# Top-k attention, routed MoE and gated MLP on one core: four chunks of one batch in place of two halves

### Which function is being tuned?

```python
# q, k, v: 4 batches, 8 heads, 576 rows, 64 columns, float32
scores = (q @ k.T) / 8
kth = 32nd largest of each row
attn = softmax(where(scores >= kth, scores, -1e9))
x = (attn @ v)  -> (2304 tokens, 512)
# routed MoE: 8 experts, w1 512x1024, w2 1024x512
do = x @ w_skip > 0                     # only these tokens are computed
e = argmax(x @ w_gate); g = max prob of softmax
x[do] += g * (relu(x[do] @ w1[e]) @ w2[e])
# gated MLP, 512 -> 1536 -> 512
out = (silu(x @ w_gate2) * (x @ w_val)) @ w_out
```

### Which lines change?

Four chunks, one batch each (576 tokens, 5 token tiles of which the last has 64 rows), take the place of two halves. A head pair is nine windows (four of each head, and one that holds the last 64 rows of both), so a chunk has 36. Each chunk's MoE and gated MLP run beside the next chunk's 36 windows on a fixed schedule: routing in windows 1 to 3, experts in windows 6 to 21 (two windows each), late experts and gather in 22, adds and turns in 23 and 24, units from 25 on, two to a window. The down product of a chunk runs beside the following chunk's windows. The last chunk's MoE has no attention beside it. Expert tiles hold 64 tokens; the second expert product is made in two halves of 256 columns on the two halves of the array. Expert weights go through a ring of five 1 MB buffers. The gated weights are split during chunk 0's attention and stored to DRAM as high and low parts, which each chunk loads; the split output weights stay in SBUF.

```diff
-HALVES = 2
-TOK = B * S // HALVES
-NT = TOK // P
+CH = B
+TOK = S
+NT = (TOK + P - 1) // P
...
-XS = 96
+XS = 64
...
-TB = 3
-NB = TOK // TB
+NB = TOK // 2
+UNITS = 2 * FC
...
+RING = 5
...
+W_ROUTE, W_RANKS, W_SCATTER, W_TURN, W_EXP = 1, 2, 3, 5, 6
+W_LATE = W_EXP + 2 * NE
+W_ADD, W_X, W_GATE = W_LATE + 1, W_LATE + 2, W_LATE + 3
+DOWN_AT = (3, 4, 5, 9, 12, 15, 18, W_LATE, W_ADD, W_X)
...
 # SyncE
+            def split_store(s):
+                par = s % 2
+                sp.wait_ge(split_lo, s + 1)
+                sp.dma_start(whd[s], wh[par][:, :, :, :].rearrange("p a b c -> p (a b c)").bitcast(F32)).then_inc(split_out[par], 16)
+                sp.dma_start(wld[s], wl[par][:, :, :, :].rearrange("p a b c -> p (a b c)").bitcast(F32)).then_inc(split_out[par], 16)
...
+            def expert_w(m, k):
+                q, j, r = sems[m], k // 4, k % 2
+                if k >= RING:
+                    used(q, k - RING)
+                src = first_half(w1e[j], r) if k % 4 < 2 else second_half(w2e[j], r)
+                sp.dma_start(half(k % RING), src).then_inc(q["e_w"][k % RING], 16)
...
+            def gv(m, fc):
+                par = fc % 2
+                if fc < 2:
+                    sp.wait_ge(x2_ready, NT * (m + 1))
+                else:
+                    sp.wait_ge(v_ready, UNITS * m + 2 * fc - 2)
+                sp.dma_start(wh[par][:, :, :, :].rearrange("p a b c -> p (a b c)").bitcast(F32), whd[fc]).then_inc(w_in[par], 16)
+                sp.dma_start(wl[par][:, :, :, :].rearrange("p a b c -> p (a b c)").bitcast(F32), wld[fc]).then_inc(w_in[par], 16)
...
 # TensorE
                 for m in range(EC // 2):
-                    f = s * (EC // 2) + m
-                    last = nc.tensor.matmul(pC[0:XS, :], hT[s][:, m, :], second_weights(q)[par][:, f, :], start=f == 0, stop=f == EC - 1)
+                for i in range(EC // 2):
+                    f = r * (EC // 2) + i
+                    for g in range(2):
+                        last = nc.tensor.matmul(pC[64 * g:64 * g + 64, 0:DM // 2], hT[:, f, :], weights[:, i, g * (DM // 2):(g + 1) * (DM // 2)],
+                                                start=f == 0, stop=f == EC - 1)
...
+            def beside(c, w):
+                m = c - 1
+                if w == 0 and m:
+                    unit(m - 1, UNITS - 2)
+                    unit(m - 1, UNITS - 1)
+                if w == W_ROUTE:
+                    router_tiles(m)
+                if W_EXP <= w < W_LATE:
+                    j, second = (w - W_EXP) // 2, (w - W_EXP) % 2
+                    if second:
+                        expert_second(m, j)
+                        if j + 1 < NE:
+                            turn_tokens(m, j + 1, (j + 1) // 2, (j + 1) % 2)
+                    else:
+                        expert_first(m, j)
+                if w == W_X:
+                    for t in range(3):
+                        turn_x(m, t)
+                if m and down_part(w) is not None:
+                    down(m - 1, down_part(w))
+                if w == W_LATE:
+                    late_experts(m)
+                if w >= W_GATE:
+                    unit(m, 2 * (w - W_GATE))
+                    unit(m, 2 * (w - W_GATE) + 1)
...
+            for c in range(CH + 1):
+                for w in range(WIN):
+                    n = c * WIN + w
+                    if n + 4 < N:
+                        scores(n + 4)
+                    if n < N:
+                        turn_probs(n)
+                    if c:
+                        beside(c, w)
+                    if n < N:
+                        attend(n)
+                    if c:
+                        after(c, w)
```

More of the change, by code:

```diff
@@ L59, in wait, with rows, build @@
         eng.wait_ge(sem, n)
-def before(n):
-    return 0 if isinstance(n, int) and n < 2 else n - 1
-def build(nc, qx, kx, vx, w9, w1, w2, wg, wv, wo, cst, out):
+def rows(t):
+    return LAST if t == NT - 1 else P
+def build(nc, qx, kx, vx, w9, w1, w2, wg, wv, wo, cst, tri, out):
     ctx = ExitStack()
@@ L142, in build @@
-        end1.close()
-        with ExitStack() as r:
-            a32 = sb("a32", [P, FC, TOK], F32, r)
-            with ExitStack() as r2:
[L146 to L159, removed]
+        r_ej = sb("r_ej", [P, XT, NE])
@@ new lines, in build @@
+        with ExitStack() as r:
+            tri2 = sb("tri2", [P, 2 * P], F32, r)
+        e4 = sb("e4", [P, HW])
+        with ExitStack() as r:
+            xh = sb("xh", [P, DC, TOK], F32R, r)
+            xl = sb("xl", [P, DC, TOK], F32R, r)
+            with ExitStack() as r2:
+                yg = [sb(f"yg{t}", [P, DM], F32, r2) for t in range(NT)]
+            wh = [sb(f"wh{i}", [P, 2, DC, P], F32R, r) for i in range(2)]
+            wl = [sb(f"wl{i}", [P, 2, DC, P], F32R, r) for i in range(2)]
+            th = [sb(f"th{i}", [P, NB], F32, r) for i in range(2)]
@@ new lines, in build @@
+        shifted = sem("shifted")
+        dve_step = sem("dve_step")
+        exp8 = sem("exp8")
+        assigned = sem("assigned")
+        ranks_ready = sem("ranks_ready")
+        slots_ready = sem("slots_ready")
+        tab_ready = sem("tab_ready")
+        scattered = sem("scattered")
+        gathered = [sem(f"gathered{t}") for t in range(NT)]
+        x2_ready = sem("x2_ready")
+        x2_T = sem("x2_T")
+        xh_ready = sem("xh_ready")
+        xl_ready = sem("xl_ready")
+        w_in = [sem(f"w_in{i}") for i in range(2)]
@@ new lines, in build @@
+        g_ready = sem("g_ready")
+        v_ready = sem("v_ready")
+        tanh_ready = sem("tanh_ready")
+        g_used = sem("g_used")
+        a_ready = sem("a_ready")
+        a_hi = sem("a_hi")
+        a_lo = sem("a_lo")
+        o_ready = sem("o_ready")
+        o_copied = sem("o_copied")
+        out_st = [sem(f"out_st{i}") for i in range(2)]
+        names = "e_T e_Tc e_h e_hc e_y e_yc l_w1 l_w2".split()
+        sems = [{n: sem(f"{n}_{m}") for n in names} | {n: [sem(f"{n}{i}_{m}") for i in range(2)] for n in ("e_xt", "e_ys")}
+                | {"e_w": [sem(f"e_w{i}_{m}") for i in range(RING)]} for m in range(CH)]
@@ L229, in experts_stored, with half, late_count @@
[L229 to L235, removed]
+        def half(k):
+            return eb[k][:, :].rearrange("p (c f) -> p c f", f=DM)
+        LATE_FIRST, LATE_SECOND = (2, 3), (4, 0)
+        def late_count(eng, m):
+            eng.wait_ge(tab_ready, m + 1)
+            return eng.value_load(tabs[m][0:1, XT:XT + 1], min_val=0, max_val=XT)
@@ L261, in load_second, with raw @@
[L261 to L267, removed]
+            def raw(s):
+                par = s % 2
+                wait(sp, split_lo, s - 1)
+                if s < FC:
+                    for n, w in enumerate((wg, wv)):
+                        sp.dma_start(wr[par][:, n, :, :], w.rearrange("(c p) f -> p c f", p=P)[:, :, s * P:(s + 1) * P]).then_inc(raw_in[par], 16)
+                else:
+                    f = 2 * (s - FC)
+                    sp.dma_start(wr[par][:, :, :, :].rearrange("p a b c -> p (a b c)").rearrange("p (f d) -> p f d", d=DM),
+                                 wo.rearrange("(c p) d -> p c d", p=P)[:, f:f + 2, :]).then_inc(raw_in[par], 32)
@@ L291, in gv_start @@
[L291 to L301, removed]
-            def store(hf, t, par):
-                sp.wait_ge(sems[hf]["o_copied"], t + 1)
-                sp.dma_start(out[ds(hf * TOK + t * P, P), :], osb[par][:, :]).then_inc(sems[hf]["out_st"][par], 16)
@@ L308, in _ @@
-            head(0, 0, 0, None)
-            head(0, 1, 1, None)
[L310 to L314, removed]
-            q = sems[0]
-            sp.wait_ge(scratch_zeroed, 48)
-            sp.wait_ge(q["tab_ready"], 1)
-            sp.wait_ge(q["scattered"], 16 * NT)
-            for j in range(4):
-                expert(q, j, j // 2, j % 2)
-            head1(2)
@@ L356, in _ @@
-            region_free(sp)
-            expert(q, 0, 0, 0, weights=False)
-            expert(q, 1, 0, 1)
-            with sp.Fori(1, NE // 2) as jj:
-                for par in range(2):
-                    expert(q, 2 * jj + par, jj, par)
-            late_experts(q)
-            gv_start(q)
-            down(q)
-            with sp.Fori(1, FC // 2) as ff:
-                for par in range(2):
-                    gv(q, 2 * ff + par, par)
-            with sp.Fori(0, NT // 2) as tt:
-                for par in range(2):
-                    store(1, 2 * tt + par, par)
@@ L371, in _ @@
-            store(1, NT - 1, 0)
-            for q in sems:
-                for par in range(2):
-                    sp.wait_ge(q["out_st"][par], 16 * ((NT + 1 - par) // 2))
+                        j = 2 * jj + par
+                        with sp.If(j < count + NE):
+                            e = sp.value_load(tabs[m][0:1, ds(j - NE, 1)], min_val=0, max_val=NE - 1)
+                            tokens(m, j, par)
+                            sp.wait_ge(q["e_h"], 2 * j)
+                            for r in range(2):
```

(294 more changed lines are left out.)

1025 lines of the change are left out of this document (351 added, 674 removed).

### Where does the old version spend its time?

One profiled execution on the slowest core, in us unless ns is written; L12 is line 12 of the kernel. 1 busy time (PEld: TensorE's weight loads), 2 busy tenths in 40 slices (PEclk: granted clock), 3 DMA queues, 4 the chain that ended last, 5 costly groups with the idle time before them and its releaser, 6 DMA issues.

```text
span 1404.6 us, 25547 instructions
## 1 busy us (share of the span) xinstructions
PE 1220.5 (87%) x9536; PEld 952.3 (68%) x9536; DVE 855.3 (61%) x1704; ACT 515.8 (37%) x983; POOL 622.7 (44%) x394
## 2 busy tenths in 40 slices
PE   5878878778769999997799999989789938999899
PEld 2555555555546666664688889968556618999787
DVE  7999999999668888865998886252000022222400
ACT  3454544555324545543445444142111112222222
POOL 5666666666336555535665555133500022222143
PEclk9576665767557999997799999999989968999999
DMA  7000000000008566623011101200499651110000
GB/s 288 1 30 30 29 30 0 28 29 29 29 32 307 195 234 225 232 73 118 31 60 59 31 16 32 91 16 23 171 327 359 245 186 53 45 44 15 0 30 37
DMA packets 72078, 133.78 MB, mean 95 GB/s; under 512 B 4183, under 2 KB 28887, under 8 KB 71712
## 3 DMA queue, kind: packets, MB, share of 16 engines
q1 hardware_dynamic: 66864, 114.33, 23.4%
q0 software_dynamic: 3200, 14.67, 2.8%
q10 hardware_dynamic: 1904, 3.34, 0.7%
HBM read 114.32 MB, written 20.65 MB: 96 GB/s over the span
## 4 chain that ended last, share of the span: by engine, by line
PE 64%; issue 18%; DVE 10%; DMA 3%; POOL 3%; ACT 2%; DVEq 1%; SPq 0%; ACTq 0%; POOLq 0%
PE pC L1036 8%; PE psS L947 7%; DVE wk L746 5%; PE psTU L956 4%; PE psTU L965 4%; PE pB L1025 3%; PE pA L1025 3%; DVE m L737 3%; PE pA L1074 2%; PE pA L1088 2%; PE pA L1076 2%; DMA yg<-ys_scratch,slot 2%; PE pA L1075 2%; PE pA L1089 2%; PE pA L1090 2%
## 5 line engine op out<-in xcount | busy, mean ns | idle before, releaser
L395 POOL TENSOR_SCALAR sc<-sc,m 128x576 f32<-128x576 f32 x144 | 249.3, 1731 | 280.0 <-DVE m L737 163.6
L737 DVE MAX8 m<-wk 128x8 f32<-128x576 f32 x432 | 310.2, 745 | 0.7
L947 PE MATMUL psS<-qk 64*128 64x288 f32 (+1 forms) x576 | 237.5, 545 | 18.9 <-POOL ex L388 9.8
L746 DVE MATCH_REPLACE8 wk<-m,wk 128x576 f32<-128x576 f32 x288 | 213.8, 742 | 0.0
L397 POOL TENSOR_TENSOR ex<-sc,ex 128x576 f32<-128x576 f32 x144 | 203.2, 1411 | 12.0
L965 PE MATMUL psTU<-vb,pT 128*64 128x65 f32 x2880 | 141.4, 258 | 62.0 <-ACT pT L496 62.0
L965 PEld LDWEIGHTS psTU<-vb,pT 128*64 128x64 f32 x2880 | 120.1, 166 | 105.1 <-ACT pT L496 89.5
L956 PE MATMUL psTU<-cs,ex 128*128 128x128 f32 x720 | 141.2, 340 | 42.6 <-POOL ex L397 42.4
L956 PEld LDWEIGHTS psTU<-cs,ex 128*128 128x128 f32 x720 | 100.7, 172 | 111.9 <-POOL ex L397 72.6
L947 PEld LDWEIGHTS psS<-qk 64*128 64x128 f32 (+1 forms) x576 | 124.7, 240 | 62.8 <-issue 16.8
L485 ACT ACTIVATE sc<-psS 128x576 f32<-128x576 f32 x144 | 93.8, 652 | 189.3 <-PE psS L947 187.4
(11 more groups left out here) (141 smaller groups left out, 2046.4 us busy)
## 6 DMA issues: line engine op xcount, KB each, us to landing
w1b<-in_w SPq DMA_DIRECT2D x13, 2048.0 KB, 8.9
w2b<-in_w SPq DMA_DIRECT2D x13, 2048.0 KB, 10.2
w1c<-in_w SPq DMA_DIRECT2D x4, 2048.0 KB, 9.8
w2c<-in_w SPq DMA_DIRECT2D x4, 2048.0 KB, 11.0
wr<-in_wg SPq DMA_DIRECT2D x24, 256.0 KB, 2.9
wr<-in_wv SPq DMA_DIRECT2D x24, 256.0 KB, 3.1
wor<-in_wo SPq DMA_DIRECT2D x6, 1024.0 KB, 9.6
qk<-in_qx SPq DMA_DIRECT2D x16, 352.0 KB, 3.1
```

Of the source, the lines that this page charges most:

```text
L395: nc.gpsimd.tensor_scalar(sc[p % SB][:, :], sc[p % SB][:, :], m8[p % SB][:, TOPK - 1:TOPK], None, ALU.is_ge).then_inc(mask_ready, 1)
L737: nc.vector.max(m8[p % SB][:, 8 * r:8 * r + 8], (wk[p % 2] if r else sc[p % SB])[:, :]).then_inc(done, 1)
L746: nc.vector.match_replace(out=wk[p % 2][:, :], in_to_replace=m8[p % SB][:, 8 * r:8 * r + 8], in_values=(wk[p % 2] if r else sc[p % SB])[:, ...
L947: last = nc.tensor.matmul(psS[:, a, 0:S // 2], qk[hh][lo:hi, col:col + P], qk[hh][lo:hi, QW + a * (S // 2):QW + (a + 1) * (S // 2)], start ...
```

### How fast was the old version?

| | |
|---|---|
| median of 3 runs | 1407.45 us (1406.25 to 1413.8) |
| profiled execution | 1406.41 us, span 1404.6 us |
| TensorE busy | 1220.5 us, 87% |
| VectorE busy | 855.3 us, 61% |
| GpSimd busy | 622.7 us, 44% |
| ScalarE busy | 515.8 us, 37% |
| HBM | 114.32 MB read, 20.65 MB written |
| pure attention, about 12 to 372 us | VectorE busy 175.95 of the 180 us from 40 to 220 |
| experts beside attention, 424 to 620 us | TensorE 193.18 of 196 us |
| units beside attention, 700 to 886 us | TensorE 186.00 of 186 us |
| half 1's experts, 1015 to 1126 us | TensorE 105.00 of 111 us, DMA at 295 GB/s |
| half 1's units, 1170 to 1318 us | TensorE 148.00 of 148 us |
| half 1's down product, 1318 to 1405 us | TensorE 77.11 of 87 us |

### What did the forecast say?

VectorE was taken to bound pure attention (5.2 us a window), TensorE everything else. Terms of -94 + 62 + 20 - 10 + 35 = +13 gave 1420 us, range 1345 to 1480; slower had chance 0.48.

### Did it help?

Slower: a run takes 10.7% more time than it did.

The changed kernel takes 1562.03 us, the kernel before 1410.62 us in the runs beside it: ratio 1.107 (1.101 to 1.113). The forecast was 1420 us, 1345 to 1480.

The account below looks back on a forecast made before the run.

Parts of the forecast that it names:

- the prediction's premise that TensorE sets the time wherever MoE work runs: All stages outside pure attention: TensorE sets the time; beside MoE an attention window costs it 2.6 us plus the MoE's matmuls.
- an expert tile at 8.6 us: Expert stages: a 64-token tile costs TensorE 8.6 us against 13.3 before; 33.5 tiles, 288 us, replace 17, 226 us: +62 us.
- two further terms: Attention windows moved beside MoE, -94 us; and stalls, units and down product, +45 us.
- The doubled tile count: Expert stages: four chunks need 32 tiles plus perhaps one or two late ones, where 17 ran before; +62 us.
- 36 windows moved for -94 us: Attention: 36 of 72 windows that ran alone at 5.2 us now cost 2.6 us of TensorE beside MoE: about -94 us.
- Stalls, units and down product, +45 us: MoE and gated MLP: down product and units +20 us, weights split once -10 us, routing and gather stalls +35 us.
- the +35: Routing and gather stalls: four of each at 20 us, 160 us, against about 125 us before: +35 us.
- The prediction's rival: Routings and gathers: shorter, hidden behind attention windows queued on VectorE; stalls come to 80 us, kernel 1340 us; faster: chance 0.39.

### Why was the prediction wrong?

**Main cause.** An expert tile's tokens were loaded too late. In the changed kernel SyncE issues tile j+1's 128 KB of tokens behind weight loads that must wait until TensorE has read the buffer they overwrite, half a tile ahead of their use. TensorE stood 70.2 us in 19 waits for them, and after most of these ran at half clock for some microseconds. Issuing the same loads two tiles ahead brought 1562 to 1479 us on the same queue and to 1476 us on ScalarE's queue: 83 to 86 of the 151 us lost, with nothing else changed. So the prediction's premise that TensorE sets the time wherever MoE work runs did not hold in the expert stages: there a load did.

**The step that failed: an expert tile at 8.6 us.** The prediction priced a 64-token tile from the durations of its matmuls, 33.5 x 8.6 = 288 us against 226 for the 17 larger tiles before: +62. The matmuls came out as priced or cheaper (the first product 3.9 us at full clock, the second 3.6, against 4.6 and 3.5). But what the expert stages leave for a tile, with 2.6 us taken off for each attention window and 4.1 for each piece of down product, is 12.6 us, so 33 cost 417 us, and before it was 12.4, so 17 cost 210: +207 in place of +62. That is 145 us, about the miss of 142; two further terms were off by 40 and 47 us and cancel each other, which is luck. The price left out that a tile needs an operand which arrives by DMA, and put the wait for it at nothing. In the old kernel a tile's tokens were issued ahead of its weights, some 35 us before their use, and TensorE waited for them once, 5.2 us. In the new one they stand behind the weights in SyncE's program, and this order was not read against TensorE's progress.

**Half clock after a wait.** The wait is dearer than its idle time. In chunk 0's expert stage TensorE idled 15 us for tokens, and with the tokens early the stage is 25 us shorter (133 to 108), since TensorE's busy time for the same work falls too, from 118.0 to 106.8 us. The Trainium skill's page "TensorE: Matmul & The Clock Gate", in "HAM oscillation — how this bites in real kernels", describes a kernel that waits for DMA between short bursts and so starts every burst at the lower clock. This trace agrees in part: the scores take 2.21 us right after the wait that ends at 299 us and 1.16 us right after the one that ends at 317, and of the six waits of chunk 0's expert stage three are followed at once by scores at half clock.

**The doubled tile count** was foreseen and priced too low even with the tokens early: a tile then costs 9.4 us, in place of 8.6. Leaving out 17 of the 33 tiles, with a part of the output, then takes 1476 to 1305 us, 10.1 us a tile, and lands below the kernel before. So the 69 us that remain are less than the price of the 16 extra tiles; each carries 4 MB of weights whatever its width. That these tiles are all that remains is not shown: chunk 0, below, has its share.

**Attention alone, 36 windows moved for -94 us: too much.** The prediction took VectorE's seven passes, 5.2 us, as the price of a window alone, and 2.6 us of TensorE as its price beside MoE. Before, a window alone took 364 / 72 = 5.06 us, after 216 / 36 = 6.0. So moving 36 of them beside MoE brought 364 - 216 - 94 = 54 us. In chunk 0 the chain from 130 us on is TensorE at half clock (2.21 + 1.27 + 1.35 us, and 0.71 of ScalarE between): 5.6 us, over VectorE's price; from 54 to 130 us it is GpSimd. Of the score products ahead of the first routing 47 took about 2.3 us and 27 about 1.2 before; after, 36 and 6. Leaving out ten of the twelve splits that now share these windows moved the stage by 3 us only. Adding 12 transposes of a constant to each window of TensorE, with all splits in place, put 37 of the 42 score products at about 1.2 us and made the stage 25 us shorter, VectorE busy throughout it. So the half clock is what costs here. With these transposes and the tokens early the kernel takes 1439 us, 1.7% more than the kernel before. What keeps the old kernel's 72 windows more often at full clock than the new one's 36 was not tried.

**Stalls, units and down product, +45 us: too much, or offset.** What is left of the 151 us after +207 and -54 is about -2. Four routings and four gathers were priced at 20 us each, 160 against 125 before; but 125 us is about the 46 and 80 us of one routing and one gather stretch, and the kernel before has two of each (half 1's lie at 960 to 1024 and 1128 to 1170 us, with TensorE busy 49.91 of 64 and 13.53 of 42 us). So the two sides of the +35 were not counted alike. No run took these terms apart.

**The prediction's rival, in which routings and gathers hide behind attention and the kernel takes 1340 us,** did not come about either: with the waits for tokens gone, the kernel is still 4.7% slower than before. Whether the stalls themselves were shorter than priced, no run shows.

### What carries over to other kernels?

When a stage is cut into smaller pieces, price each piece with its loads as well as its matmuls, and put no wait at nothing without a reason: read in program order what each issuing engine waits for ahead of each load, and compare that with when the consumer needs it. A small load that is issued behind buffer-freeing waits of big ones can become the critical path (70 us of waits here, with the DMA engines 64 to 70% busy); issue it as soon as its own buffer is free. And a tile that carries a fixed 4 MB of weights should not be made twice as often without counting its whole price.

### What did the runs show of the hardware that was not expected?

More work made TensorE faster: 12 transposes of a constant in each attention window took most score products of chunk 0 from 2.28 to 1.23 us (37 of 42 at the faster rate in place of 4) and the stage's end from 229 to 204 us.

Loads of 128 KB on the queue that carries 1 MB weight loads landed in 7.5 and 8.4 us (medians of two kernels); with 24 of the 33 on another engine's queue the median was 3.1 us, with the same weights loaded. The Trainium skill's page "DMA: Bandwidth & Descriptors", in "Queues, rings and completion order", says that SyncE and ScalarE each own a ring on each of the same DMA engines and that a ring's descriptors are consumed in order. The medians agree with that; that it did not matter for the time here is shown by two runs, 1479 us with the early loads on the weights' queue and 1476 us with them on the other.

The clock in a profile's rows can be missing changes. With half of the tiles left out, the row for 120 to 228 us (clock in the third column from the end) reads 1.00, while the score products in it take as long as at half clock (41 of the 42 ahead of the first routing do):

```profile
120.00:228.00 108.00, 92.92 (x551) 64.25 (x551) 89.89 (x184) 54.23 (x104) 82.18 (x49) 1.00 0.30 97
```

```profile
140.25 2.28 PE L865 MATMUL psS<-qk 64*128 64x288 f32 x4
```

So the readings of the clock above rest on the durations of equal matmuls.
